# Turning probabilities, router rows and gathered rows by transfers and VectorE instead of TensorE

## What was changed

Three turns are made another way. A VectorE transpose turns each square of 32x32 within its 32 partitions, so the four quarters of a row are first brought by transfers onto the partitions where each square has to end.

- Probabilities of blocks 8 to 35 are stored to memory (`send_out`), read back in four transfers (`take_back`) and turned by VectorE (`turn_squares`). The steps of attention before them move two slots ahead, and more of them stand in the first slots.
- The stored rows of groups 0 to 6 are read back in four transfers (`take_back_y`) and turned by VectorE (`turn_back`); the router's weights are loaded a second time in the matching order (`router_q`).
- Tiles 10 to 39 are gathered by four indirect transfers of quarter rows each, with a table of row numbers times four plus the quarter (`tab_q`), and turned by VectorE (`turn_rows`) into `v_nat1`. The loads of `w1` for experts 2 to 7 are four transfers for each unit instead of one, so that its rows match.

```diff
-    S_LATE = {5: 0, 6: 2, 7: 4}
+    S_LATE = {5: 0, 6: 2, 7: 4, 8: 6, 9: 9, 10: 12, 11: 14, 12: 17}
...
+            def send_out(n):
+                sp.wait_ge(scaled, n + 1 - OPEN)
+                if n >= SQUARE + 2:
+                    sp.wait_ge(squares_in, 64 * (n - 1 - SQUARE))
+                sp.dma_start(p_rows[n % 2], prob(n).rearrange("p c m -> p (c m)")).then_inc(p_out[n % 2], 16)
+
+            def take_back(n):
+                sp.wait_ge(p_out[n % 2], 16 * outs(n))
+                if n > SQUARE:
+                    sp.wait_ge(pT_done, n)
+                for a in range(4):
+                    sp.dma_start(squares[a * Q4:(a + 1) * Q4].rearrange("p (b w) -> p b w", b=4),
+                                 p_rows[n % 2, :, a * P:(a + 1) * P].rearrange("(b c) w -> c b w", c=Q4)).then_inc(squares_in, 16)
...
+            def take_back_y(g):
+                sp.wait_ge(y_stored, 16 * (g + 1))
+                for j in range(4):
+                    sp.dma_start(y_row[j * Q4:(j + 1) * Q4].rearrange("p t (b w) -> p (t b) w", b=4),
+                                 x2_rows[g * GT:(g + 1) * GT, j * P:(j + 1) * P].rearrange("(b c) w -> c b w", c=Q4)).then_inc(y_back, 16)
...
-                if n < KC:
+                if n < KC and e >= AHEAD:
+                    for j in range(4):
+                        sp.dma_start(raw[j * Q4:(j + 1) * Q4, n % 4], w1_q[e, j, n]).then_inc(raw_e[n % 4], 16)
+                elif n < KC:
...
+                if n >= SQUARES:
+                    if n == SQUARES:
+                        pool.wait_ge(quarters_done, 1)
+                    pool.nop(nofuse=True)
+                    e, a = divmod(m, TILES)
+                    for b in range(4):
+                        pool.indirect_dma_start(x_g[:, n % 2, b * P:(b + 1) * P], None, x2_quarters,
+                                                bass.IndirectOffsetOnAxis(tab_q[:, b, e - AHEAD, a, 0:1], 0)
+                                                ).then_inc(gathered[n % 2], 16)
+                    return
...
-                if (n := stage(s, -18, S_LATE)) is not None:
+                if (n := stage(s, -20, S_LATE)) is not None:
                     scores(n)
-                if (n := stage(s, -14, P_LATE)) is not None:
+                if (n := stage(s, -13, P_LATE)) is not None and n < SQUARE:
                     turn_p(n)
-                if (n := stage(s, -13, PV_LATE)) is not None:
+                if (n := stage(s, -12, PV_LATE)) is not None:
                     values(n)
-                if 1 <= g < GROUPS - 1 and f in (2, 3):
-                    turn_y(g - 1, f - 2, ps_m)
...
                 for a in range(TILES):
                     down(e, a)
-                    if e < NE - 1:
-                        turn_g(TILES * (e + 1) + a)
...
+            def turn_rows(n):
+                dve.wait_ge(gathered[n % 2], gathers(n))
+                if n > SQUARES:
+                    dve.wait_ge(xt_hi, n)
+                    dve.wait_ge(xt_lo, n)
+                dve.nop(nofuse=True)
+                dve.transpose(x_t.rearrange("p s (b c) -> p b s c", b=4),
+                              x_g[:, n % 2].rearrange("p (b s r) -> p b s r", b=4, s=KC)).then_inc(xt_turned, 1)
...
                 for a in range(TILES):
+                    if e < NE - 1:
+                        turn_rows(TILES * (e + 1) + a)
                     if e < NE - 1 and a < KC:
                         low(e + 1, a)
```

More of the change, by code:

```diff
@@ L39, in attention_two_moe_program @@
     WARM = 6
-    S_LATE = {5: 0, 6: 2, 7: 4}
[L42 to L49, removed]
+    S_LATE = {5: 0, 6: 2, 7: 4, 8: 6, 9: 9, 10: 12, 11: 14, 12: 17}
+    E_LATE = {5: 1, 6: 3, 7: 5, 8: 8, 9: 11, 10: 13, 11: 16}
+    SUM_LATE = {4: 0, 5: 2, 6: 4, 7: 6, 8: 9, 9: 12, 10: 14, 11: 17}
+    P_LATE = {4: 1, 5: 3, 6: 5, 7: 7, 8: 12, 9: 15}
+    PV_LATE = {4: 2, 5: 4, 6: 6, 7: 8, 8: 13, 9: 16}
+    X_LATE = {4: 3, 5: 5, 6: 7, 7: 10, 8: 14, 9: 17}
+    K_LATE = {3: 4, 7: 5, 13: 6}
+    MIXED_LATE = {3: 3, 7: 4, 14: 5}
+    V_LATE = {5: 3, 9: 4, 17: 5}
+    SQUARE = 8
+    Q4 = P // 4
     NE, _, F2 = w1.shape
@@ L62, in attention_two_moe_program @@
     PER = TT
+    SQUARES = AHEAD * TILES
+    Q4 = P // 4
     COLS = NE * PER
+    BACK = GROUPS - 2
     MORE = 40
@@ L80, in sem @@
             return ctx.enter_context(nc.semaphore(name))
+        p_rows = nc.dram_tensor("p_rows", (2, P, DM), F32, kind="Internal").ap()
         x2_rows = nc.dram_tensor("x2_rows", (TOK + 2 * P, DM), F32, kind="Internal").ap()
@@ L108, in attention_two_moe_program @@
         router = sb("router", [P, KC, 2 * NE])
-        CONSTS = 15
+        router_q = sb("router_q", [P, KC, 2 * NE])
+        CONSTS = 16
         warm = sb("warm", [P, 1])
@@ L140, in attention_two_moe_program @@
         more_i = sb("more_i", [P, 3, MORE], I32)
+        quarter = sb("quarter", [P, 1], I32)
+        tab_q = sb("tab_q", [P, 4, NE - AHEAD, TILES, 2], I32)
         idx_r = sb("idx_r", [P, 1], I32)
@@ L161, in attention_two_moe_program @@
         v_nat1 = sb("v_nat1", [P, DM])
+        squares = v_nat1[:]
+        x_t = v_nat1[:].rearrange("p (k m) -> p k m", k=KC)
         s_msk = cut(GP, P)
@@ L236, in attention_two_moe_program @@
         probs = sem("probs")
+        p_out = [sem(f"p_out{u}") for u in range(2)]
+        squares_in = sem("squares_in")
         rcp_done = sem("rcp_done")
@@ L264, in attention_two_moe_program @@
         r_turned = sem("r_turned")
+        y_back = sem("y_back")
         x2T_done = sem("x2T_done")
@@ L282, in attention_two_moe_program @@
         left_done = sem("left_done")
+        tab_q_in = sem("tab_q_in")
+        quarters_done = sem("quarters_done")
         raw_e = [sem(f"raw_e{s}") for s in range(4)]
@@ L299, in attention_two_moe_program @@
         out_d = w_out.rearrange("(f p) n -> f p n", p=P)
+        x2_quarters = x2_rows.rearrange("t (j w) -> (t j) w", j=4)
         x2_grp = x2_rows[0:TOK].rearrange("(g t p) d -> g p t d", t=2, p=P)
         w1_d = w1.rearrange("e (k p) f -> e k p f", p=P)
+        w1_q = w1.rearrange("e (j s r) f -> e j s r f", j=4, s=KC)
         w2_d = w2.rearrange("e (m t p) d -> e m p t d", p=P, t=2)
@@ L309, in attention_two_moe_program, with turned_at, loads, gathers @@
         ORDER = [0, 1, 2, 5, 6, 7, 3, 4, 8, 9] + list(range(AHEAD * TILES, ALL))
+        def turned_at(n):
+            return ps_xt.rearrange("p (k m) -> p k m", k=KC) if n < SQUARES else x_t
         def turn_no(m):
             return ORDER.index(m)
+        def loads(q):
+            return 16 * sum(4 if i // UNITS >= AHEAD and i % UNITS < KC else 1 for i in range(q % 4, q + 1, 4))
+        def gathers(n):
+            return 16 * sum(1 if i < SQUARES else 4 for i in range(n % 2, n + 1, 2))
         def is_early(m):
@@ L364, in seen, with quarters, by_quarter, outs @@
             return mask[:, at + c0:at + c1]
+        def quarters(a):
+            return a.rearrange("p (a c r) -> p a c r", a=4, c=GP)
+        def by_quarter(n):
+            c0, c1 = keys(n)
+            return quarters(prob(n).rearrange("p c m -> p (c m)"))[:, c0 // Q4:c1 // Q4]
+        def outs(n):
+            return (n - SQUARE) // 2 + 1
         def place(n):
@@ L466, in _ @@
             for s in range(LAST + 2):
-                if (t := at_slot(s, 6, -21, TT)) is not None:
+                if (n := stage(s - 2, -17, SUM_LATE)) is not None and n >= SQUARE:
+                    take_back(n)
+                if (n := stage(s - 1, -17, SUM_LATE)) is not None and n >= SQUARE:
+                    send_out(n)
+                t = K_LATE[s] if s in K_LATE else at_slot(s, 6, -23, TT)
+                if t is not None and (s in K_LATE or t > 6):
                     load_k(t)
                     load_q(t)
-                if s in MIXED_LATE:
-                    load_mixed(MIXED_LATE[s])
-                elif (t := at_slot(s, 6, -18, TT)) is not None and t > 4:
+                t = MIXED_LATE[s] if s in MIXED_LATE else at_slot(s, 6, -17, TT)
+                if t is not None and (s in MIXED_LATE or t > 5):
                     load_mixed(t)
-                if s == V_LATE:
-                    load_v(3)
-                elif (t := at_slot(s, 6, -15, TT)) is not None and t > 3:
+                t = V_LATE[s] if s in V_LATE else at_slot(s, 6, -14, TT)
+                if t is not None and (s in V_LATE or t > 5):
                     load_v(t)
@@ L482, in _ @@
                         sp.dma_start(router[:, :, n * NE:(n + 1) * NE], src.rearrange("(k p) e -> p k e", p=P)).then_inc(small_in, 16)
+                        for j in range(4):
+                            sp.dma_start(router_q[j * Q4:(j + 1) * Q4, :, n * NE:(n + 1) * NE],
+                                         src[j * P:(j + 1) * P].rearrange("(s r) e -> r s e", r=Q4)).then_inc(small_in, 16)
                     sp.dma_start(noise_s[:], noise.rearrange("(t p) e -> p t e", p=P)).then_inc(small_in, 16)
@@ L485, in _ @@
                     store_y(g)
```

(93 more changed lines are left out.)

18 lines of the change are left out of this document (6 added, 12 removed).

## The computation

```python
def reference(q, k, v, moe_*, moe2_*):
    x = attention(q, k, v)            # 4 batches, 8 heads, 576 tokens, head size 64, window of 64 keys
    x = x.transpose(0, 2, 1, 3).reshape(2304, 512)
    x = (sigmoid(x @ w_gate) * (x @ w_val)) @ w_out        # 512 -> 1536 -> 512
    # second layer: 8 experts, each token to its best two
    noisy = x @ r_gate + log1p(exp(x @ r_noise)) * noise
    top2, weight = best two of noisy, softmax of the two
    for e in range(8):
        rows = tokens that chose e
        out[rows] += weight[rows, e] * (maximum(x[rows] @ w1[e], 0) @ w2[e])
    return out                         # 2304 x 512, float32
```

## Where the time went without the edit

| | before |
|---|---|
| time, median of 3 runs | 1051.87 us |
| the profiled execution: its time, its span | 1052.11 us, 1050.4 us |
| TensorE matmul busy | 1029.0 us, 98% |
| VectorE busy | 393.5 us, 37% |
| ScalarE busy | 387.0 us, 37% |
| GpSimd busy | 234.3 us, 22% |
| mean granted TensorE clock | 0.996 of full speed |
| moved by DMA | 95.28 MB, mean 91 GB/s |

### Its profile

The page is one execution under the profiler, slowest core; times in us unless marked ns, Lnnn a source line. Parts: engine busy times, 40 slices in busy tenths (PEclk is TensorE's granted clock), DMA queues, the critical chain, the costliest instruction groups (busy, mean ns, idle before and its releaser), DMA issues. The chain is left out here.

```text
span 1050.4 us, 18816 instructions
## 1 busy us (share of the span) xinstructions
PE 1029.0 (98%) x7489; PEld 941.3 (90%) x7489; DVE 393.5 (37%) x1113; ACT 387.0 (37%) x941; POOL 234.3 (22%) x225
## 2 busy tenths in 40 slices
PE   8999999999999999999999999999999999999994
PEld 7999999999999999999999898898998989898983
DVE  4663243332424333342445434333433324343310
ACT  5553343433324343432344423333423333333310
POOL 2770022021201202110022323211303040312111
PEclk9999999999999999999999999999999999999998
DMA  6642122021212112210224232652616263543312
GB/s 220 205 154 71 41 87 76 26 71 61 71 54 79 59 33 71 61 42 1 100 84 148 76 91 52 198 133 63 178 46 160 88 150 101 140 121 101 61 16 37
DMA packets 48249, 95.28 MB, mean 91 GB/s; under 512 B 9504, under 2 KB 14624, under 8 KB 48160
## 3 DMA queue, kind: packets, MB, share of 16 engines
q1 hardware_dynamic: 35696, 66.22, 19.2%
q0 software_dynamic: 12032, 27.31, 12.7%
q10 hardware_dynamic: 432, 0.52, 0.2%
HBM read 72.35 MB, written 21.68 MB: 90 GB/s over the span
## 5 line engine op out<-in xcount | busy, mean ns | idle before, releaser
L775 PEld LDWEIGHTS bank<-xr,wr 128*128 128x128 f32 x2592 | 325.0, 191 | 9.7 <-issue 0.8
L775 PE MATMUL bank<-xr,wr 128*128 128x256 f32 x2592 | 327.7, 283 | 0.4 <-issue 0.4
L853 PE MATMUL bank<-wr 128*128 128x256 f32 (+1 forms) x1536 | 229.8, 310 | 0.6 <-DVE xr L1397 0.3
L853 PEld LDWEIGHTS bank<-wr 128*128 128x128 f32 x1536 | 226.1, 190 | 1.4 <-DVE wr L1397 0.6
L792 PE MATMUL bank<-wr,hr 128*128 128x512 f32 x648 | 176.5, 407 | 0.0
L1291 DVE SCALAR_TENSOR_TENSOR arena<-arena,bank 128x256 f32<-128x256 f32 x108 | 45.4, 420 | 250.7 <-ACT arena L1039 250.7
L1039 ACT ACTIVATE arena<-bank 128x256 f32<-128x256 f32 x108 | 41.3, 383 | 264.9 <-PE bank L775 264.9
L868 PE MATMUL bank<-wr 128*128 128x512 f32 x576 | 136.3, 393 | 0.0
L792 PEld LDWEIGHTS bank<-wr,hr 128*128 128x128 f32 x648 | 113.7, 188 | 23.2 <-issue 2.2
L868 PEld LDWEIGHTS bank<-wr 128*128 128x128 f32 x576 | 106.6, 188 | 21.4
L612 POOL DMA_INDIRECT out<-arena,tab x34 | 53.4, 1572 | 283.7 <-ACT arena L1118 275.3
(11 more groups left out here) (123 smaller groups left out, 786.3 us busy)
## 6 DMA issues: line engine op xcount, KB each, us to landing
arena<-moe_w SPq DMA_DIRECT2D x64, 512.0 KB, 4.5
arena<-gv SPq DMA_DIRECT2D x12, 512.0 KB, 3.8
out<-zeros POOLq DMA_DIRECT2D x20, 256.0 KB, 2.7
x_rows<-arena SPq DMA_DIRECT2D x9, 512.0 KB, 3.1
arena<-v SPq DMA_DIRECT2D x34, 128.0 KB, 2.8
arena<-v SPq DMA_DIRECT2D x17, 256.0 KB
arena<-k SPq DMA_DIRECT2D x17, 256.0 KB, 3.6
arena<-q SPq DMA_DIRECT2D x16, 256.0 KB, 3.7
```

Of the source, the lines that this page charges most:

```text
L775: mm = pe.matmul(o, gv_w[:, f, w, kk], xr[:, g % 2, x, kk], start=(m + kk + n == 0), stop=(kk == KC - 1 and n == 2), skip_group_check=True)
L853: mm = pe.matmul(ps_h[u % 2][:, 0:n], w1_r[e % 2][:, a, kk, f * P:(f + 1) * P], xT[p][:, b, kk], start=(kk + x == 0), stop=(kk == KC - 1 a ...
```

## Forecast, written ahead of the run

The prediction took TensorE to bound the kernel: 13.8 us (30 expert-stage turns) plus 15.1 us (42 loop turns) save 28.9 us, less 1 us added for the gathers' lag, giving 1024 us, between 1018 and 1036.

## Timing with the edit

New time over old: 0.983, so faster.

The changed kernel takes 1033.19 us (median of 4 runs, 1031.49 to 1035.86) against 1051.80 us for the kernel before on the same chip: 18.6 us less, ratio 0.983 with a 95% interval of 0.9818 to 0.9843. The forecast was 1024 us.

A forecast was written before the change was run, and what follows sets the result against it.

The forecast's parts named there:

- The bound: Whole kernel: TensorE, busy for 98% of the span at clock 0.996, so time taken out of its order comes off the end.
- The price of a turn in the loop: Loop over hidden slices: the instruction behind a turn starts 0.36 us after it, so each turn removed saves that.
- the term of 15.1 us: Loop over hidden slices: saving from 42 turns (probabilities and router rows) taken off TensorE at 0.36 us each.
- The price of a turn between second layers: Expert stage: a turn between second-layer matmuls costs TensorE 0.46 us, so 30 turns of gathered tiles give 13.8 us.
- the waits of the expert stage: Expert stage: the fifth tile's lag on GpSimd just fits before TensorE needs its hidden rows; 1 us added over all.
- That just fits: Next first layer: fifth tile lands some 31 us after the previous second layer began; TensorE needs hidden rows at about 34.
- 28.9 us of savings: Expert stage and loop together: 13.8 us from 30 turns and 15.1 us from 42, all on the path.
- slow transfers: Experiments' rival for the expert-stage waits: more and smaller transfers are themselves slow; earlier gathers gain under 5 us; no chance given.
- a full VectorE: Experiments' rival for the expert-stage waits: VectorE has too much work there; earlier gathers leave 1033 us; no chance given.
- The strongest way to the other side: Expert stage: first layer does not absorb GpSimd's lag; 2 us on 30 tiles cost 60 us, kernel 1083; slower 0.06.
- VectorE's own cost: VectorE, 37% busy: a turn of 128x512 should cost about 0.7 us, estimated from its 691 ns rows of that size.

## Review

### Why the direction was right and two terms were not

**The bound was read rightly.** TensorE was busy for 98% of the span at a granted clock of 0.996, and what left its list came off the end. With only the probabilities' and router rows' turns taken from it, the kernel took 1032.56 us, and the kernel before, measured beside it, 1051.22: 18.7 us for 42 turns. The deepened schedule and the added transfers of the loop brought no new wait.

**The price of a turn in the loop was too low: 0.36 us, and it is 0.44.** The forecast took the distance from the turn's start to the start of the next instruction. That leaves out what the turn does to its neighbours: the six output matmuls behind it took 1.47 us from start to start, and 1.39 without a turn ahead of them. The sound way is to compare whole slots: 4.71 us with a turn, 4.26 us bare. Twenty-eight turns added without use cost 12.0 to 12.4 us, 0.43 to 0.44 each. So the term of 15.1 us should have been 18.5. The Trainium skill, page "TensorE: Matmul & The Clock Gate", section "Part 4: PE-mode transpose", gives about 275 ns for one transpose on TensorE in a kernel's context, beside a figure for 128x128 in bf16. The trace's mean for one of 128x128 in float32 agrees (273 ns), yet four together cost 0.44 us, as they overlap (four fill a row of 0.60 us); the busy time of such a row is not its price.

**The price of a turn between second layers was nearly right.** 13.8 us were forecast for 30 turns, from 5.91 against 5.45 us between them. With the waits removed (gathers queued one scatter earlier, 1017.89 us) against the version with these turns on TensorE (1032.56 us) they are worth 14.7 us, 0.9 more than forecast.

**The main miss: the waits of the expert stage were priced at 1 us and cost 15.7.** This is the main cause of the outcome: the gathered rows' part saves 14.7 us of turns and loses 15.7 us by waits of TensorE, so the whole gain, 18.6 us, is that of the loop. Of the 15.7 us, 12.4 are the six waits themselves in one profile; the rest is what each restart costs and a first layer that ran at a lower clock behind one of them. The chain in the changed kernel:

- Four gathers and a scatter take GpSimd 7.5 us a tile, and a second layer takes TensorE 5.45. From the second scatter of an expert on GpSimd has no rest and falls behind by 2 us a tile.
- The fifth tile's turn starts on VectorE 849.47 - 818.23 = 31.2 us behind the start of the second layer. The forecast had 31.
- VectorE and ScalarE have this turn, its high part and its low part ahead of the new expert's first hidden rows. These are ready at 33.8 us (852.02).
- TensorE begins the next first layer at 27.2 us, has two banks for its slices, and stops after two slices. Two slices are one row of 4.35 us (24 matmuls). The third needs a bank that is free only when the first slice's hidden rows are split. So TensorE stands from 31.6 us, here 2.27 us long, and 1.42 to 2.78 us in each of six experts.

The forecast had every step of this but the last number: it set TensorE's need of the hidden rows "at about 34 us", and it does not say from what. From 27.2 us that would be two slices of 3.4 us, or three of the true 2.1; but there are two banks, and the need comes at 27.2 + 4.2 = 31.4 us. With that the same reasoning gives 33.8 - 31.4 = 2.4 us for each of six experts, 14 us. "That just fits" hung on the one time that was not read from rows.

**That the time lies only 9 us from the forecast is partly luck.** Two errors worked against each other: the turns were worth 33.4 us (18.7 and 14.7) and not 28.9, and the waits cost 15.7 us and not 1. With the forecast's own 28.9 us of savings and the true waits it would have come to 1051.87 - 28.9 + 15.7 = 1038.7 us, above the forecast's upper bound of 1036.

Two edits show the chain from both ends: with the gathers issued one scatter earlier and nothing else changed the kernel took 1017.89 us, and with the gathers as late as before but the fifth tile's turn moved behind five slices, 1017.97 us. With one gather for each tile it took 1019.62. With the loads of `w1` made whole again, so that there were fewer transfers, nothing was won (1037.12 us). The rival causes, slow transfers and a full VectorE, are thereby excluded as the main one: the first two edits leave all transfers and all of VectorE's work in place and still win the 15.7 us back.

**The strongest way to the other side did not come.** It was that GpSimd's lag costs 2 us on each of 30 tiles. It costs about 2.6 us for each of six experts (15.7 in all). The first layer absorbs the rest: TensorE works on it for 28 us, in which no new rows come to be scattered, and GpSimd catches up and then rests (20.86 us before the first scatter of the second layer that starts at 818.23).

**VectorE's own cost was right.** A turn of 128x512 was estimated at 0.7 us and takes 0.71. The Trainium skill, page "VectorE: DVE Perf Modes", section "The three transpose paths", says that VectorE turns blocks of 32x32 only; no run here tests that limit. The four transfers for each turn are there to get around it. They are the larger price of the detour: for a gathered tile 0.71 us of VectorE stand against four gathers on GpSimd, about 5 us, where one took 1.01.

### What to carry to other kernels

When work leaves the bounding engine, price it by whole periods with and without it, not by the row's length or the distance to its successor. Then follow each replacement to the first instruction of the bounding engine that stands behind it in some other engine's list, and read both times, when it is ready and when it is wanted, from rows: a transfer that is early enough for its data can still be too late for its place in an in-order list. If it is, issue it earlier, or move its consumer in the list to behind the urgent ones; either edit took this kernel from 1033 to 1018 us.

### What the runs showed of the hardware

A gather's time on GpSimd does not go by the bytes: one of 128 whole rows of 2 KB takes a median of 1.01 us (mean 1.06), one of 128 quarter rows of 512 B a median of 0.96 us (mean 1.06). So four quarters cost nearly four times one whole row. Both have 128 rows, so whether the time goes by the rows or by the instruction is not shown. The Trainium skill, page "DMA: Bandwidth & Descriptors", section "SWDGE vs HWDGE vs iDMA", says that on this path a GpSimd core computes the descriptors in software; a cost that does not grow with the bytes agrees with it.

The waits had a second price that was not expected: in some of them the granted clock fell. The changed kernel, run again and profiled, in stretches of 5 us (columns: stretch, length, busy us and instructions of TensorE, its weight loads, VectorE, ScalarE and GpSimd, granted clock, DMA share, GB/s), with its wait of 2.45 us ending at 965.13, and then its timeline:

```profile
960.00:965.00 5.00, 2.68 (x16) 2.36 (x14) 1.79 (x3) 1.73 (x3) 3.98 (x3) 1.00 0.65 136
965.00:970.00 5.00, 4.87 (x19) 4.87 (x20) 3.29 (x5) 2.46 (x5) 0.00 (x0) 0.66 0.48 67
970.00:975.00 5.00, 5.00 (x31) 5.00 (x30) 3.57 (x5) 2.44 (x4) 0.00 (x0) 1.00 0.00 0
```

```profile
849.84 24.29 PE L954 MATMUL bank<-wr 128*128 128x384 f32 x168 [2.21 <-DVE wr L1513]
...
965.13 25.83 PE L954 MATMUL bank<-wr 128*128 128x384 f32 x168 [2.45 <-DVE wr L1513]
```

Behind that wait the clock is 0.66 of full speed for 5 us, so part of the stretch ran at 1.2 instead of 2.4 GHz, and the same 168 matmuls took 25.83 us where they take 24.29. In the run with whole loads of `w1` it happened twice (25.67 and 25.86 us), and twice in the run with the added turns (25.86 and 25.84 us, behind waits of 1.84 and 2.32 us). Behind a wait of 2.61 us in that run (24.29), and behind one of 2.78 us in the changed kernel's first profile (24.29), it did not. So the length of the wait alone does not decide it; what does is open. The lower clock is a likely reason for the wide spread of the changed kernel's times, 1030.7 to 1036.1 us, where the version with the later turn, without these waits, has 1017.77 to 1019.06. The two slowest of the changed kernel's nine executions, 1035.86 and 1036.1 us, are also the two with the lowest mean granted clock, 0.988; that was not tried by itself.
